# A fused attention and MLP block: 128-row matmuls, a wider x and a shorter kv path

## What was changed

- The matmuls and transposes that used 64 rows use 128: the last transpose of `qT`, the second product of the last gating tile, the last tile of `t1`, whose `U` rows now lie in partitions 64 to 127 below zeros. The last `y` transposes take the last 128 tokens.
- `x` writes 320 columns per half in place of 288, so that its last 64 tokens come out twice; the copies of `x_dup` on VectorE go. q's last tokens are loaded twice.
- In `kv` the doubled last tile holds the rest of v (`v_4`, a copy on ScalarE) where it held the rest of k (`k_lo4`, on VectorE); the number of matmuls stays 14.
- kv is scaled and split by two ScalarE and two VectorE operations in place of six on VectorE.
- `q_sub` of the fourth pair moves from VectorE to GpSimd, and the rest of k there covers five tiles in place of four.

```diff
+XHALF = (S + S - 4 * P) // 2
...
-                load_rest(d, q, landed, b, p, 1)
+                load_rest(d, q, landed, b, p, 2)
...
-            sp.wait_ge(s_zero, 1)
...
-                    pe.wait_ge(kvf_ready.sem, kvf_ready.done(b, p - 1))
+                    pe.wait_ge(kvl_ready.sem, kvl_ready.done(b, p - 1))
                 elif not first:
-                    pe.wait_ge(kvf_ready.sem, kvf_ready.done(b - 1, 3))
+                    pe.wait_ge(kvl_ready.sem, kvl_ready.done(b - 1, 3))
                 pe.wait_ge(klo_ready.sem, klo_ready.done(b, p))
-                pe.wait_ge(klo4_ready.sem, klo4_ready.done(b, p))
-                pe.wait_ge(vlo_ready.sem, vlo_ready.done(b, p))
+                pe.wait_ge(v4_ready.sem, v4_ready.done(b, p))
                 o = kvp(s)
                 kh, kl, vh, vl = khi(b, p), klo(b, p), vhi(b, p), vlo(b, p)
                 for j in range(TT):
                     mm(o, kh[:, j], vh[:, j], start=(j == 0), stop=False, skip_group_check=True)
-                    n = P if j < 4 else SR
-                    last = mm(o[:, 0:P], kh[0:n, j], vl[0:n, :, j, :], start=False, stop=(j == 4),
-                              skip_group_check=True)
                     if j < 4:
-                        mm(o, kl[:, j], vh[:, j], start=False, stop=False, skip_group_check=True)
+                        mm(o[:, 0:P], kh[:, j], vl[:, :, j, :], start=False, stop=False, skip_group_check=True)
+                    last = mm(o, kl[:, j], vh[:, j], start=False, stop=(j == 4), skip_group_check=True)
                 last.then_inc(kv_done.sem, 1)
...
-                nc.tensor.transpose(feat_bank(qt_slot(b, p), 1)[:, 0:SR], qfull(b, p)[0:SR, 4], ident[0:SR, 0:SR]
+                nc.tensor.transpose(feat_bank(qt_slot(b, p), 1)[:, 0:P], qfull(b, p)[:, 4], ident[:, :]
...
-                        last = mm(feat_bank(X_SLOT[m], h)[:, 0:HALF], st[:, m], mv[:, m, h * HALF:(h + 1) * HALF],
+                        last = mm(feat_bank(X_SLOT[m], h)[:, 0:XHALF], st[:, m], mv[:, m, h * XHALF:(h + 1) * XHALF],
...
-                if j == 4:
-                    pe.wait_ge(xd_ready.sem, xd_ready.done(b))
...
                 for st, mv, l in ((vn_hi[:, 4, cols], wsg_hi[:, 4], False),
-                                  (vn_hi[0:SR, 4, cols], wsg_lo[0:SR, 4], True)):
+                                  (vn_hi[:, 4, cols], wsg_lo[:, 4], True)):
...
-                j = Y_TILE[i]
-                n = P if j < 4 else SR
+                t0 = min(Y_TILE[i] * P, S - P)
                 for m in range(KT):
-                    last = nc.tensor.transpose(psum[0:n, Y_BANK[i], m * P:(m + 1) * P], us[:, m, j * P:j * P + n],
-                                               ident[:, :])
...
-                    mm(o, u4[0:n, j], y_hi[0:n, j], start=(i == 0), stop=False)
-                    last = mm(o, u4[0:n, j], y_lo[0:n, j], start=False, stop=(i == 4))
+                    mm(o, u4[:, j], y_hi[:, j], start=(i == 0), stop=False)
+                    last = mm(o, u4[:, j], y_lo[:, j], start=False, stop=(i == 4))
...
+            def v_4(b, p):
+                act.wait_ge(vlo_ready.sem, vlo_ready.done(b, p))
+                copy(vhi(b, p)[SR:P, 4, 0:P].rearrange("p (h d) -> p h d", h=2), vlo(b, p)[SR:P, :, 4, :].bitcast(F32)
+                     ).then_inc(v4_ready.sem, 1)
+
+            def kv_h(b, p):
+
+                o = kvp(p % 2)
+                act.wait_ge(kinv_ready.sem, kinv_ready.done(b, p))
+                for h in range(2):
+                    r = slice(h * DH, (h + 1) * DH)
+                    last = nc.scalar.activation(kv_hi[r, p, r], o[r, r], ACT.Copy, scale=kinv[r, p:p + 1])
+                last.then_inc(kvh_ready.sem, 1)
...
-                sub(klo(b, p)[:, 0:4], kfull(b, p)[:, 0:4], khi(b, p)[:, 0:4]).then_inc(klo_ready.sem, 1)
+                sub(klo(b, p), kfull(b, p), khi(b, p)).then_inc(klo_ready.sem, 1)
...
+                    q_sub(n, 3)
...
-            def k_lo4(b, p):
-
-                dve.wait_ge(kexp_ready.sem, kexp_ready.done(b, p))
-                sub(khi(b, p)[SR:P, 4], kfull(b, p)[SR:P, 4], khi(b, p)[SR:P, 4]).then_inc(klo4_ready.sem, 1)
-
...
-            def kv_norm(b, p):
-                kv_inv(b, p)
-                kv_scale(b, p)
...
-            def kv_scale(b, p):
+            def kv_l(b, p):
 
                 o = kvp(p % 2)
-                dve.wait_ge(kinv_ready.sem, kinv_ready.done(b, p))
-                ve.tensor_scalar(kv_full[0:DH, p, 0:DH], o[0:DH, 0:DH], kinv[0:DH, p:p + 1], None, ALU.mult)
-                ve.tensor_scalar(kv_full[DH:P, p, DH:P], o[DH:P, DH:P], kinv[DH:P, p:p + 1], None, ALU.mult
-                                 ).then_inc(kvf_ready.sem, 1)
-                dve.wait_ge(kvf_ready.sem, kvf_ready.done(b, p))
-                ve.tensor_copy(kv_hi[0:DH, p, 0:DH], kv_full[0:DH, p, 0:DH])
-                ve.tensor_copy(kv_hi[DH:P, p, DH:P], kv_full[DH:P, p, DH:P]).then_inc(kvh_ready.sem, 1)
                 dve.wait_ge(kvh_ready.sem, kvh_ready.done(b, p))
-                ve.tensor_tensor(kv_lo[0:DH, p, 0:DH], kv_full[0:DH, p, 0:DH],
-                                 kv_hi[0:DH, p, 0:DH].bitcast(F32), ALU.subtract)
-                ve.tensor_tensor(kv_lo[DH:P, p, DH:P], kv_full[DH:P, p, DH:P],
-                                 kv_hi[DH:P, p, DH:P].bitcast(F32), ALU.subtract).then_inc(kvl_ready.sem, 1)
+                for h in range(2):
+                    r = slice(h * DH, (h + 1) * DH)
+                    last = ve.scalar_tensor_tensor(out=kv_lo[r, p, r], in0=o[r, r], scalar=kinv[r, p:p + 1],
+                                                   in1=kv_hi[r, p, r].bitcast(F32), op0=ALU.mult, op1=ALU.subtract)
+                last.then_inc(kvl_ready.sem, 1)
...
-            def q_sub(b, p):
-
-                dve.wait_ge(qmax_ready.sem, qmax_ready.done(b, p))
-                dve.wait_ge(qsub_ready.sem, qsub_ready.done(b, p - 1))
-                ve.tensor_tensor(per_head(qfull(b, p)), per_head(qfull(b, p)),
-                                 qmax[:, p].rearrange("p (n a) -> p n a", a=1).to_broadcast([P, 2 * TT, DH]),
-                                 ALU.subtract).then_inc(qsub_ready.sem, 1)
 
...
-            def x_dup(b):
-
-                dve.wait_ge(xl_ready.sem, xl_ready.done(b, 3))
-                ve.tensor_copy(xT_hi[:, :, S:SXD], xT_hi[:, :, SM:S].bitcast(F32))
-                ve.tensor_copy(xT_lo[:, :, S:SXD], xT_lo[:, :, SM:S].bitcast(F32)).then_inc(xd_ready.sem, 1)
+                sub(halves(xT_lo[:, m]), feat_x(X_SLOT[m]), halves(xT_hi[:, m])).then_inc(xl_ready.sem, 1)
...
-            for t in (q_full, q_full0):
-                last = ve.memset(t[SR:P, :, 4, :], 0.0)
-            last.then_inc(s_zero, 1)
...
-            ve.memset(v_hi[:, :, :, P:P + 2].bitcast(F32), 1.0).then_inc(s_ones, 1)
-            ve.memset(v_hi0[:, :, :, P:P + 2].bitcast(F32), 1.0).then_inc(s_ones, 1)
+            for t in (v_hi, v_hi0):
+                ve.memset(t[:, :, 0:4, P:P + 2].bitcast(F32), 1.0)
+                ve.memset(t[0:SR, :, 4, P:P + 2].bitcast(F32), 1.0)
+                ve.memset(t[SR:P, :, 4, P:P + 2].bitcast(F32), 0.0).then_inc(s_ones, 1)
...
-                    k_lo4(n, 0)
                     q_sum(n, 0)
-                    k_lo4(n, 1)
                 gate(b, 0)
...
-                    kv_norm(n, 0)
+                    kv_inv(n, 0)
+                    kv_l(n, 0)
...
-                    kv_norm(n, 1)
+                    kv_inv(n, 1)
+                    kv_l(n, 1)
```

More of the change, by code:

```diff
@@ L147, in fused_block @@
         kv_hi, _ = place("kv_hi", [P, PAIRS, P], F32R)
-        kv_full, o = place("kv_full", [P, PAIRS, P])
-        kv_lo, _ = place("kv_lo", [P, PAIRS, P], F32R, o)
+        kv_lo, _ = place("kv_lo", [P, PAIRS, P], F32R)
         zone2 = at[0]
@@ L156, in fused_block @@
         vn_lo, _ = place("vn_lo", [P, TT, G], F32R, o)
-        qT_hi, _ = place("qT_hi", [P, PAIRS, S], F32R, oh)
-        qT_lo, _ = place("qT_lo", [P, PAIRS, S], F32R, o)
+        qT_hi, _ = place("qT_hi", [P, PAIRS, SXD], F32R, oh)
+        qT_lo, _ = place("qT_lo", [P, PAIRS, SXD], F32R, o)
         tmp_v, _ = place("tmp_v", [P, 2, G])
@@ L250, in feat, with feat_x @@
             return psum[:, 2 * s:2 * s + 2, 0:HALF]
+        def feat_x(s):
+            return psum[:, 2 * s:2 * s + 2, 0:XHALF]
         def feat_bank(s, half):
@@ L302, in fused_block @@
         klo_ready = event("klo_ready", 4)
-        klo4_ready = event("klo4_ready", 4)
         vhi_ready = event("vhi_ready", 4)
         vlo_ready = event("vlo_ready", 4)
+        v4_ready = event("v4_ready", 4)
         kv_done = event("kv_done", 4)
@@ L324, in fused_block @@
         xl_ready = event("xl_ready", 4)
-        xd_ready = event("xd_ready", 1)
         v_done = event("v_done", 5)
@@ L457, in _ @@
             nc.sync.dma_start(u_raw[:, 0:4, :], U[0:SM, :].rearrange("(p j) r -> p j r", j=4)).then_inc(ld_w["u"], 16)
-            nc.sync.dma_start(u_raw[0:SR, 4, :], U[SM:S, :]).then_inc(ld_w["u"], 16)
```

(74 more changed lines are left out.)

8 lines of the change are left out of this document (3 added, 5 removed).

## The program it belongs to

```python
def _attn_ref(q, k, v):
    q_s = np.exp(q - np.max(q, axis=-1, keepdims=True))
    q_s = q_s / (np.sum(q_s, axis=-1, keepdims=True) + 1e-09)
    k_s = np.exp(k - np.max(k, axis=2, keepdims=True))
    k_s = k_s / (np.sum(k_s, axis=2, keepdims=True) + 1e-09)
    kv = np.einsum('bhsd,bhse->bhde', k_s, v)
    return np.einsum('bhsd,bhde->bhse', q_s, kv)
...
def _moe_ref(x, w_in, g_ln, w_sg, b_sg, w_out):
    h = gelu(x @ w_in)                      # tanh form
    u, v = (h[..., :512], h[..., 512:])
    v_n = layernorm(v) * g_ln
    v_s = np.einsum('ts,bsd->btd', w_sg, v_n) + b_sg[None, :, None]
    return x + (u * v_s) @ w_out
...
def _moe2_ref(x, U, V, w_ch1, w_ch2):
    u = x + (x.transpose(0, 2, 1) @ U @ V).transpose(0, 2, 1)
    return u + np.maximum(u @ w_ch1, 0.0) @ w_ch2
```

## Where the time went without the edit

| | before |
|---|---|
| time, median of three runs | 1544.83 us |
| span of the profiled execution | 1542.2 us |
| TensorE matmuls (PE) busy | 1468.8 us, 95%, 7865 instructions |
| weight loads (PEld) busy | 1261.6 us, 82% |
| VectorE (DVE) busy | 758.4 us, 49%, 1276 instructions |
| ScalarE (ACT) busy | 472.5 us, 31%, 780 instructions |
| GpSimd (POOL) busy | 375.6 us, 24%, 299 instructions |
| from 300 to 380 us: PE, DVE, ACT, POOL busy | 75.05, 68.92, 35.99, 38.09 us of 80 |
| from 690 to 1542 us: PE, DVE, ACT, POOL busy | 840.75, 179.56, 151.96, 60.26 us of 852 |

### One profiled run, no edit

The page is one execution under the profiler, slowest core; times in us unless marked ns, Lnnn a source line. Parts: engine busy times, 40 slices in busy tenths (PEclk is TensorE's granted clock), DMA queues, the critical chain, the costliest instruction groups (busy, mean ns, idle before and its releaser), DMA issues.

```text
span 1542.2 us, 20142 instructions
## 1 busy us (share of the span) xinstructions
PE 1468.8 (95%) x7865; PEld 1261.6 (82%) x7865; DVE 758.4 (49%) x1276; ACT 472.5 (31%) x780; POOL 375.6 (24%) x299
## 2 busy tenths in 40 slices
PE   5799999999999999999999999999999999999997
PEld 4598988888788988888888888888888888888886
DVE  6897988888897978874431121211112121111111
ACT  4444445344444445354321111111111111111111
POOL 4362625525363625431300101001010100001010
PEclk9999999999999999999999999999999999999999
DMA  7312121222213130217100000000000000000000
GB/s 198 89 43 64 42 72 43 57 72 49 80 42 80 32 72 32 49 34 238 63 1 28 28 28 28 28 1 28 28 28 27 27 27 20 7 27 27 0 27 28
DMA packets 129706, 73.01 MB, mean 47 GB/s; under 512 B 98496, under 2 KB 115008, under 8 KB 128640
## 3 DMA queue, kind: packets, MB, share of 16 engines
q1 hardware_dynamic: 129664, 72.42, 16.5%
HBM read 53.52 MB, written 18.87 MB: 47 GB/s over the span
## 4 chain that ended last, share of the span: by engine, by line
PE 65%; DVE 26%; issue 4%; ACT 2%; POOL 2%; DMA 1%; SPq 1%; DVEq 0%; ACTq 0%; POOLq 0%
PE psum L781 9%; PE psum L783 8%; PE psum L871 8%; PE psum L873 8%; PE psum L782 8%; PE psum L872 8%; PE psum L623 4%; DVE kmx L1330 2%; PE psum L596 2%; DVE g_full L1484 2%; DVE k_hi L1404 2%; DVE kv_hi L1373 2%; POOL us L1235 2%; DVE qsum L1397 1%; DVE tmp_u L1480 1%
## 5 line engine op out<-in xcount | busy, mean ns | idle before, releaser
L1590 DVE SCALAR_TENSOR_TENSOR hid_lo<-psum,hid_hi 128x512 fp32r<-128x512 f32 x144 | 99.6, 692 | 617.8 <-ACT hid_hi L1061 617.8
L1061 ACT ACTIVATE hid_hi<-psum 128x512 fp32r<-128x512 f32 x144 | 86.1, 598 | 577.2 <-PE psum L783 577.2
L781 PE MATMUL psum<-ub_hi,slab_hi 128*128 128x512 f32 x576 | 227.3, 395 | 0.0
L871 PE MATMUL psum<-hid_hi,slab_hi 128*128 128x512 f32 x576 | 224.2, 389 | 1.1 <-ACT tmp_u L922 1.1
L783 PE MATMUL psum<-ub_hi,slab_lo 128*128 128x512 f32 x576 | 224.5, 390 | 0.0
L873 PE MATMUL psum<-hid_hi,slab_lo 128*128 128x512 f32 x576 | 224.2, 389 | 0.0
L782 PE MATMUL psum<-ub_lo,slab_hi 128*128 128x512 f32 x576 | 224.2, 389 | 0.0
L872 PE MATMUL psum<-hid_lo,slab_hi 128*128 128x512 f32 x576 | 224.1, 389 | 0.0
L1315 POOL TENSOR_TENSOR oT<-ub_lo,ub_hi 128x512 f32<-128x512 f32 x36 | 46.3, 1318 | 703.3 <-PE psum L886 701.0
L871 PEld LDWEIGHTS psum<-hid_hi,slab_hi 128*128 128x128 f32 x576 | 108.1, 188 | 23.7 <-issue 1.3
L783 PEld LDWEIGHTS psum<-ub_hi,slab_lo 128*128 128x128 f32 x576 | 108.1, 188 | 23.0
(11 more groups left out here) (155 smaller groups left out, 2870.4 us busy)
## 6 DMA issues: line engine op xcount, KB each, us to landing
ub_full<-u_scratch SPq DMA_DIRECT2D x9, 1024.0 KB, 5.6
k_full<-in_k SPq DMA_DIRECT2D x64, 128.0 KB, 2.7
v_full<-in_v SPq DMA_DIRECT2D x32, 256.0 KB, 2.8
q_full<-in_q SPq DMA_DIRECT2D x64, 128.0 KB, 2.7
u_scratch<-us SPq DMA_DIRECT2D x32, 256.0 KB, 2.1
slab_full<-in_moe_w_ch SPq DMA_DIRECT2D x32, 256.0 KB, 5.7
out_dram<-obuf SPq DMA_DIRECT2D x8, 1024.0 KB, 3.9
k_full<-in_k SPq DMA_DIRECT2D x64, 32.0 KB, 2.3
```

Source lines behind the costliest of these rows:

```text
L781: mm(o, slab_hi[m][:, 0, wc], ub_hi[s][:, kk], start=(kk == 0), stop=False)
L871: mm(o, slab_hi[m][:, 1, wc], hid_hi[:, m % 2], start=(m == 0), stop=False)
L1061: nc.scalar.activation(hid_hi[:, m % 2], psum[:, 4 + m % 2, :], ACT.Relu).then_inc(hh_ready.sem, 1)
L1590: ve.scalar_tensor_tensor(out=hid_lo[:, m % 2], in0=psum[:, 4 + m % 2, :], scalar=0.0, in1=hid_hi[:, m % 2].bitcast(F32), op0=ALU.max, op1 ...
```

## A guess before measuring

The prediction took TensorE, busy about 75 of 80 us a batch and waiting mostly for VectorE, as the bound: 1544.8 less 28 us of TensorE's stream and 5 us of waits gives about 1512 us, 1498 to 1530 in 8 of 10 cases.

## Timing with the edit

Change in run time: -2.5%.

The changed kernel took 1505.98 us, the median of four runs (1505.24 to 1507.21), beside 1544.84 us for the kernel before. The ratio is 0.9745, with a 95% interval of 0.9732 to 0.9758: 38.9 us less. The profiled execution spans 1503.5 us, against 1542.2 us.

The account below looks back on a forecast made before the run.

Parts of the forecast that it names:

- TensorE gives up 3.5 us a batch by leaving 64-row matmuls, less the wider x: Batch loop: gating 2.0 us, kv 1.0, t1 0.4, qT about 0.4, less 0.3 for x; 28 us in eight batches.
- These microseconds count in full on the time: Batch loop: TensorE's 28 us in eight batches come off the kernel time, provided the other engines keep up.
- the prediction's term: Gating tiles: an excursion to 64 rows and back costs 0.5 us; four in a batch give 2.0 us.
- VectorE has 3 to 4 us less ahead of the last gate: VectorE's chain before the last gate: 3 to 4 us less, more than the 2 us TensorE gains there.
- The wait for g does not grow and may shrink by 0.6 us a batch, 5 us in all: TensorE's wait behind VectorE's gates, 13.2 us in seven batches: no growth, perhaps 0.6 us less a batch, 5 us in all.
- The way over ScalarE costs a stall of perhaps 1 us a pair: kv path: handing kv from VectorE to ScalarE and back stalls perhaps 1 us per pair.
- One more subtraction on GpSimd costs under 0.5 us a batch: GpSimd, ahead of the third pair's k split: one more 1.3 us subtraction costs TensorE under 0.5 us a batch.
- The slower outcome, near 1550 us, by stalls of 1.5 and 2 us more a batch: ScalarE's order stalls gates 1.5 us more than saved, GpSimd delays kv and qT 2 us; near 1550 us; slower 0.05.
- the 28 us: Batch loop: TensorE's forecast saving over eight batches, at 3.5 us a batch.

## Review

### Why the prediction was right, and where it was not

The forecast was 1512 us, 1498 to 1530, with a chance of 0.92 for faster; the kernel took 1505.98 us, 38.9 us less than the kernel before. **The main cause is that VectorE's list lost operations that read and wrote SBUF alone and stood waiting for GpSimd: the casts of kv (in a batch three of eight took 1.35 to 1.42 us, where one takes 0.19 us beside an idle GpSimd), the split of k's last rows (up to 1.27 us, else 0.29 us) and the copies of x's last tokens (1.51 to 1.57 us each, else 0.29 us). TensorE then waits 1.8 us a batch for the other engines in place of 5.0 us.** With the old six operations for kv put back the changed kernel took 1537.9 us, 32 us more. With four operations in their place that read PSUM, all on VectorE, it took 1500.7 us. With the split of k put back, and with it one 64-row matmul a pair, it took 1530.0 us, and with the copies of x put back and no matmul touched, 1518.5 us. These costs add up to more than the 38.9 us, so they are not independent: with the old kv operations or the split of k put back, TensorE waits for up to 3.8 or 2.0 us at one point of a batch and its clock falls behind it in seven and six batches. How much of the 38.9 us the shorter stream of TensorE carries once VectorE keeps up was measured for the gating tiles alone; for kv, qT and t1 it is not shown.

- *TensorE gives up 3.5 us a batch by leaving 64-row matmuls, less the wider x.* The size of the stream was nearly right: 3.3 us a batch between the two traces. Its parts were off: the gating tiles gave 1.4 us, not 2.0, kv 0.9 us where I had 1.0, qT 0.9 us and t1 0.3 us where I had 0.4 each, and the wider x cost 0.5 us, not 0.3. The price of a gating tile was taken from the first one, the dearest, and not all of it was the rows: with the copies of x put back and every gating matmul at 128 rows, the gating tiles took 0.37 us more a batch. On the switch between 64 and 128 rows, the Trainium skill's page "TensorEngine Tiling (Array Packing)", section "Key Properties", states that a change of the tiling mode drains TensorE. The trace is in keeping with it: in the kernel before, one 64-row matmul of kv, printed as 64*128 among 128*128 ones, starts 0.21 us after its neighbour and the next one 0.25 us after it, where 0.11 us is the rule.
- *These microseconds count in full on the time.* This step failed. In the kernel before, the 128 rows of gating, t1 and qT alone gave 6.8 us (1539.9 against 1546.7 us); in the changed kernel the 64 rows of gating, put back, cost 0.9 us (about 2 us with the clock set apart), where the prediction's term says 16 us. What TensorE saves there it spends in waiting for VectorE: with the 64 rows back the wait for kv was 0.2 us a batch, and 1.1 us with 128 rows.
- *VectorE has 3 to 4 us less ahead of the last gate.* Right: from the end of its gelu work in the third batch (353.3 us before, 342.1 us after) to the start of the last gate (371.9 and 357.1 us) VectorE took 18.6 us before and 15.0 us after.
- *The wait for g does not grow and may shrink by 0.6 us a batch, 5 us in all.* The mechanism was right and this is the term that was mis-sized: TensorE's waits fell from 5.0 to 1.8 us a batch, some 22 us over the seven batches that have them. The wait for g of 1.9 us went wholly, and that for the first gelu, 1.0 us a batch, which the prediction had not looked at, went with the copies of x. A new wait of 1.1 us for kv came.
- *The way over ScalarE costs a stall of perhaps 1 us a pair.* Right: VectorE waits 1.01 and 1.14 us for it in the trace after. With kv on VectorE alone, in four operations, the kernel was faster still, by 5.3 us: 2.7 us of it in the start, the rest in batches of 79.0 us and one fall of the clock less.
- *One more subtraction on GpSimd costs under 0.5 us a batch.* Right: 0.2 us of waiting for the rest of k.
- *The start of the kernel.* The prediction had no term for it. The first value matmuls begin 7.9 us later, at 70.2 us. With the kv path on VectorE alone this was 67.5 us, with the old kv path 69.5 us, and with the new kv path alone in the kernel before 69.7 us; with the 128 rows alone it stayed at 63.0 us. Three parts of the 7.9 us are seen in the trace: 3.2 us lie ahead of the first matmul of x; then TensorE waits 2.9 us for a split of x that stands in VectorE's list behind a weight split of 4.83 us beside GpSimd, 1.21 us in the kernel before; and TensorE's clock is down from 67 to 73 us, where it was not before. What makes the first 3.2 us late is left open.
- *The slower outcome, near 1550 us, by stalls of 1.5 and 2 us more a batch.* It did not come: the wait for the rest of k was 0.2 us a batch and the wait for g went away. Its own sum was off: stalls that eat the 28 us end at 1545 us or below, not at 1550.

That the total came within 6 us of the forecast was partly luck, since two errors offset each other: the batches won 46.6 us (38.6 us from the first t1 shown to the last, over six batches; 8.0 us in the first batch and the last) where I had 33, and the start lost 7.9 us that I did not count.

The sum had no term for TensorE's clock either. In the batch loop the changed kernel lost it once and the kernel before twice. In the kernel with the 128 rows alone it fell in seven batches, in six of them after a wait of 1.1 to 1.4 us for kv: the gating tile behind it took 5.3 us at a mean granted clock of 0.68, and 3.8 us at 1.00. What a part is worth therefore depends on the others. The new kv path gave nothing in the kernel before (1546.95 against 1546.7 us) and 32 us as the last part put in. The 128 rows and the new kv path together gave 3.7 us (1542.1 against 1545.8 us), and the parts that were still missing, the split of k and the copies of x above all, the other 36 us.

### What to carry to other kernels

When an operation of VectorE on a small tile takes seven times as long as its like elsewhere in the trace, look at what GpSimd does in the same moment, and try to give the operation an input in PSUM before giving it to another engine. In this kernel kv on VectorE in that form was 5.3 us faster than the way over ScalarE. A stage in which two engines each wait for the other in turn is sized by the longer list of the two: a cut in the shorter list is worth what the next wait leaves of it, so undo one part at a time and look at where the wait has gone. Small waits that a change removes may be worth more than their length, where TensorE's clock falls behind them.

### What the runs showed of the hardware

A cast of 64 by 64 from SBUF to SBUF took 0.19 us alone and 1.35 to 1.42 us beside a GpSimd subtraction of 1.4 us; in the start of the kernel before one took 4.4 us, with GpSimd busy throughout. A split of 64 by 128 with both inputs in SBUF took 0.29 us, and 1.08 us beside GpSimd; a weight split of 128 by 1024 took 1.21 us, and 4.83 us beside GpSimd. Operations of 64 by 64 that read PSUM and at most one SBUF tile took 0.29 us each with GpSimd busy.

TensorE's granted clock fell to its lower level, 1.2 GHz, behind short waits in an otherwise dense stream, and one fall cost about 1.5 us. The length of the wait alone doesn't decide it: it fell in the kernel with the 128 rows alone behind a wait of 1.09 us, and in the changed kernel in one of the five batches that wait for 1.1 us; in the kernel before, the wait of 1.9 us for g had a fall behind it in two batches of seven. With the old kv path in the changed kernel, a wait of 3.7 to 3.8 us had one behind it in seven of seven. What else decides was not tried.
